# y turned, split and routed inside the attention groups instead of in a block behind them

## The diff under test

ScalarE writes each y into an order of three parts per head. Behind each chunk TensorE turns y into x^T, ScalarE takes that out of PSUM, and GpSimd splits it; the logits of a group are made in the next group, and those of the last one at the end. The store of the rows, their loading and the block `prepare` go. The first expert's weights are loaded at the start of the last group, cast on ScalarE behind its first chunk, and their low parts are made on GpSimd. Features stand in a new order, so each slice of w1 is loaded by six DMAs instead of one. Several tiles share memory, the norms stand at later rows of the inversion, and the folds are placed in three groups instead of five. The diff, cut:

```diff
-NORMS = (0, 1, 2, 3, 9, 10, 11, 12, 13, 14, 15, 16)
+NORMS = (8, 9, 10, 11, 22, 23, 24, 25, 26, 27, 28, 29)
...
+def feature_rows(a):
+
+    by_head = a.rearrange("(j h i d) m -> h i j d m", h=2, i=PARTS, d=D // PARTS)
+    for h in range(2):
+        for i in range(PARTS):
+            yield (2, HEADS[h], by_head[h, i]) if i == 2 else (h, HEADS[i], by_head[h, i])
...
+        square = gd[:].rearrange("q p t -> q (p t)")[:, 0:PAIRS * D].rearrange("q (p d) -> q p d", d=D)
...
-        y = sb("y", [128, PAIRS, D])
+        y = sb("y", [128, B, PARTS, QP * D // PARTS])
...
-        BODY = COMPOSE + 2 * (TURN + WIDE)
+        ORDER = [("keys", 0, TURN + WIDE), ("queries", 0, TURN + WIDE), ("keys", 1, TURN + WIDE)]
+        for g in range(GROUPS):
+            ORDER += [("compose", g, COMPOSE)] + [("logits", g - 1, 1)] * (g > 0) + [("x", (g, 0), 2)] + [("back", g - 1, 1)] * (g > 0) + [("x", (g, 1), 2)]
+            ORDER += [("queries", g + 1, TURN + WIDE)] * (g + 1 < GROUPS) + [("keys", g + 2, TURN + WIDE)] * (g + 2 < GROUPS)
+        ORDER += [("logits", GROUPS - 1, 1), ("back", GROUPS - 1, 1)]
+        AT = {(kind, g): sum(n for _, _, n in ORDER[:i]) for i, (kind, g, _) in enumerate(ORDER)}
...
-        FOLD_BODIES = 5
+        FOLD_BODIES = 3
...
                 if not nxt:
                     sp.wait_ge(upd_done, TURNS * g)
-                    sp.wait_ge(v3o_done, FC)
-                    for i in range(2):
-                        sp.wait_ge(v3o_stored[i], 16 * FC // 2)
-                    for i in range(K):
-                        rows = slice(i * 128, (i + 1) * 128)
-                        sp.dma_start(w1_raw[:, :, rows], w1[0, rows].rearrange("p (f m) -> p f m", m=128)
-                                     ).then_inc(w_loaded, 16)
-                    sp.dma_start(w2_raw, w2[0].rearrange("(f p) n -> p f n", p=128)).then_inc(w_loaded, 16)
-                for c in range(GROUP):
-                    if nxt and c == GROUP - 1:
-                        sp.wait_ge(resid_ready, TURNS * g + TURNS)
-                        load(v_in, g + 1, v_raw, v_loaded)
-                    for b in range(QUADS):
-                        sp.wait_ge(y_ready, TURNS * g + QUADS * c + b + 1)
-                        for h in range(2):
-                            sp.dma_start(x_out[h, g, c, b], y[h * HALF:(h + 1) * HALF, b * QP:(b + 1) * QP, :]
-                                         ).then_inc(y_stored[b], 16)
+                    sp.wait_ge(made, at_q(g) + TURN)
+                    sp.wait_ge(inv_ready, 2 * g + 2)
+                    for f in range(FC):
+                        for k, rows, src in feature_rows(w1[0][:, f * 128:(f + 1) * 128]):
+                            sp.dma_start(w_raw[rows, 0, f, k * 128:(k + 1) * 128], src).then_inc(w_loaded, 16)
+                    sp.dma_start(w_raw[:, 1], w2[0].rearrange("(f p) n -> p f n", p=128)).then_inc(w_loaded, 16)
+                if nxt:
+                    sp.wait_ge(resid_ready, TURNS * g + TURNS)
+                    load(v_in, g + 1, v_raw, v_loaded)
...
+            def split_x(g, c):
+                part = slice(c * B * CHUNK, (c + 1) * B * CHUNK)
+                pool.wait_ge(copied, AT["x", (g, c)] + 2)
+                if g == GROUPS - 1 and c == 0:
+                    for i in range(2):
+                        pool.wait_ge(v3o_stored[i], 16 * FC // 2)
+                pool.tensor_copy(x_hi[:, g, :, part], x_raw[:, g, :, part]).then_inc(x_high, 1)
+                pool.wait_ge(x_high, GROUP * g + c + 1)
+                pool.tensor_tensor(x_lo[:, g, :, part], x_raw[:, g, :, part], x_hi[:, g, :, part].bitcast(F32), ALU.subtract
+                                   ).then_inc(x_low, 1)
+
+            def split_w(i):
+                m, fs = i % 2, slice(i // 2 * 2, i // 2 * 2 + 2)
+                pool.wait_ge(w_high, i + 1)
+                pool.tensor_tensor(w_lo[:, m, fs], w_raw[:, m, fs], w_hi[:, m, fs].bitcast(F32), ALU.subtract).then_inc(w_low, 1)
 
...
+                if g > 0:
+                    split_x(g - 1, 1)
+                split_x(g, 0)
                 if nxt:
                     values(g + 1, 1 - par)
+                else:
+                    for i in range(FC):
+                        split_w(i)
+                    split_x(g, 1)
 
...
+            def take_x(g, c):
+                at, part = AT["x", (g, c)], slice(c * B * CHUNK, (c + 1) * B * CHUNK)
+                if g == 3 and c == 0:
+                    act.wait_ge(v3o_done, FC)
+                act.wait_ge(made, at + 1)
+                act.copy(x_raw[:, g, 0:2, part].rearrange("q k (b t) -> q b k t", b=B),
+                         prep_bank[at % 2][:].rearrange("q (b k t) -> q b k t", b=B, k=2)).then_inc(copied, 1)
+                act.wait_ge(made, at + 2)
+                act.copy(x_raw[:, g, 2, part], prep_bank[(at + 1) % 2][:, 0:B * CHUNK]).then_inc(copied, 1)
+
+            def take_logits(g):
+                at = AT["logits", g]
+                act.wait_ge(made, at + 1)
+                act.copy(logit_t[:], prep_bank[at % 2][0:E, :]).then_inc(copied, 1)
+
+            def take_back(g):
+                at = AT["back", g]
+                act.wait_ge(made, at + 1)
+                act.copy(shares[:, g * SUB:(g + 1) * SUB].rearrange("q s e -> q (s e)"), prep_bank[at % 2][:, 0:SUB * E]
+                         ).then_inc(copied, 1)
+
...
-                if nxt2:
-                    lengths(g + 2)
                 for c in range(GROUP):
                     take(g, (4 * c + 1, 4 * c + 2))
                     for done, out, ready in ((write_done, delta, write_ready), (y_done, y, y_ready)):
                         if out is y:
                             take(g, (4 * c + 3,))
+                            if c == 0 and g > 0:
+                                take_logits(g - 1)
                         for b in range(QUADS):
                             act.wait_ge(done, TURNS * g + QUADS * c + b + 1)
+                            src = banks[b][:, 0:QP * D]
                             if out is y:
-                                act.wait_ge(y_stored[b], 32 * (GROUP * g + c) + 1)
-                                dst = y[:, b * QP:(b + 1) * QP, :]
+                                act.copy(y[:, b].rearrange("q i (j d) -> q j i d", j=QP),
+                                         src.rearrange("q (j i d) -> q j i d", j=QP, i=PARTS)).then_inc(ready, 1)
                             else:
-                                dst = delta[:, b]
-                            act.copy(dst.rearrange("q p d -> q (p d)"), banks[b][:, 0:QP * D]).then_inc(ready, 1)
+                                act.copy(delta[:, b].rearrange("q p d -> q (p d)"), src).then_inc(ready, 1)
+                    if c == 0 and nxt2:
+                        lengths(g + 2)
                     take(g, (4 * c + 4,))
+                    take_x(g, c)
+                    if c == 0 and g > 0:
+                        take_back(g - 1)
+                    if c == 0 and not nxt:
+                        act.wait_ge(w_loaded, 16 * (2 * PARTS * FC + 1))
+                        for i in range(FC):
+                            m, fs = i % 2, slice(i // 2 * 2, i // 2 * 2 + 2)
+                            act.copy(w_hi[:, m, fs], w_raw[:, m, fs]).then_inc(w_high, 1)
                 if nxt:
                     queries(g + 1, g)
                 if nxt2:
                     keys(g + 2, par, g)
-
-            for b in range(QUADS):
-                act.sem_inc(y_stored[b], 1)
 
...
+            def turn_x(g, c):
+                at = AT["x", (g, c)]
+                pe.wait_ge(y_ready, TURNS * g + QUADS * c + QUADS)
+                out = bank(at, 0)
+                for b in range(B):
+                    mm = pe.transpose(out[:, b * 128:(b + 1) * 128], y[:, b, 0:2].rearrange("q i n -> q (i n)"), ident[:])
+                mm.then_inc(made, 1)
+                out = bank(at, 1)
+                for b in range(B):
+                    for head in HEADS:
+                        mm = pe.matmul(out[head, b * CHUNK:(b + 1) * CHUNK], y[head, b, 2], ident[head, head],
+                                       start=True, stop=True)
+                mm.then_inc(made, 1)
+
+            def logits(g):
+                out = bank(AT["logits", g], 0)
+                pe.wait_ge(gate_ready, 2)
+                pe.wait_ge(x_low, GROUP * g + GROUP)
+                for k in range(K):
+                    for w, x in ((gate_hi, x_hi), (gate_lo, x_hi), (gate_hi, x_lo)):
+                        mm = pe.matmul(out[:], w[:, k], x[:, g, k], start=(k == 0 and w is gate_hi and x is x_hi),
+                                       stop=(k == K - 1 and x is x_lo))
+                mm.then_inc(made, 1)
+
+            def back(g):
+                out = bank(AT["back", g], 0)
+                pe.wait_ge(copied, AT["logits", g] + 1)
+                for u in range(SUB):
```

(137 more changed lines are left out.)

150 lines of the change are left out of this document (10 added, 140 removed).

## The program it belongs to

```python
def _attn_ref(q, k, v, beta):                      # 4 x 8 heads, 768 steps, 48 features
    k_n = k / (np.linalg.norm(k, axis=-1, keepdims=True) + 1e-06)
    for t in range(S):
        kt, vt, bt = (k_n[:, :, t], v[:, :, t], beta[:, :, t, None])
        y[:, :, t] = np.einsum('bhd,bhde->bhe', q[:, :, t], state)
        v_old = np.einsum('bhde,bhd->bhe', state, kt)
        state = state + bt[:, :, :, None] * np.einsum('bhd,bhe->bhde', kt, vt - v_old)
    return y

def _moe_ref(x, w_gate, w1, w2):                   # x 3072 x 384, 8 experts, 1024 hidden
    logits = x @ w_gate
    P = np.exp(logits - logits.max())
    for _ in range(8):
        P /= P.sum(1, keepdims=True) + 1e-09
        P /= P.sum(0, keepdims=True) + 1e-09
        P *= N / E
    for e in range(E):
        out += P[:, e:e + 1] * (np.maximum(x @ w1[e], 0.0) @ w2[e])
    return out

def _moe2_ref(x, w1, w2, w3, w_out):
    return ((x @ w1) * (x @ w2) @ w3) @ w_out
```

## Baseline

| what | us |
|---|---|
| time, median of 3 runs | 2355.25 (2354.09 to 2358.32) |
| the profiled execution's own time | 2342.97 |
| its span | 2341.2 |
| TensorE busy | 2229.4 (95%) |
| VectorE busy | 684.7 (29%) |
| ScalarE busy | 517.8 (22%) |
| GpSimd busy | 464.6 (20%) |
| one 512-column matmul of the expert stage, mean | 0.39 |

### One profiled run, no edit

How to read it: one execution, slowest core, us unless ns; L and a number is a source line. 1 busy time by engine, 2 the same in 40 slices (tenths; PEclk the granted TensorE clock), 3 DMA queues, 4 the chain that set the end, 5 groups by cost and what they waited for, 6 DMA issues and landing times.

```text
span 2341.2 us, 41566 instructions
## 1 busy us (share of the span) xinstructions
PE 2229.4 (95%) x16566; PEld 1861.9 (80%) x16566; DVE 684.7 (29%) x1292; ACT 517.8 (22%) x953; POOL 464.6 (20%) x393
## 2 busy tenths in 40 slices
PE   4889897899999999999999999999999999999996
PEld 3777777678888888888888888888888888788885
DVE  6766552632122222222222222222222222311111
ACT  2333333311211121121121112112112111322221
POOL 1210011211311130141131113114103211422321
PEclk7787797999999999999999999999999999999998
DMA  9454434010110020020011002002000100100000
GB/s 151 81 91 74 73 53 128 33 47 9 33 35 9 8 63 6 9 63 9 4 35 37 9 8 59 9 9 63 9 4 29 43 9 4 54 14 14 14 20 20
DMA packets 210568, 84.38 MB, mean 36 GB/s; under 512 B 155184, under 2 KB 203312, under 8 KB 210480
## 3 DMA queue, kind: packets, MB, share of 16 engines
q1 hardware_dynamic: 208464, 78.35, 14.7%
q10 hardware_dynamic: 2016, 4.72, 0.6%
HBM read 71.94 MB, written 11.11 MB: 35 GB/s over the span
## 4 chain that ended last, share of the span: by engine, by line
PE 79%; issue 1%; DVE 1%; POOL 0%; DVEq 0%; ACT 0%; POOLq 0%; ACTq 0%
PE mbank L1070 33%; PE mbank L1084 33%; PE mbank L1241 9%; PE mbank L1256 4%; DVE sums L1008 0%; POOL early L928 0%; DVE early L992 0%; DVE h_lo L983 0%; DVE x_lo L1203 0%; ACT h_hi L957 0%; DVE stage L1219 0%; DVEq L707 0%; DVE sums L1011 0%; POOL sums L922 0%; POOL sums L916 0%
## 5 line engine op out<-in xcount | busy, mean ns | idle before, releaser
L983 DVE SCALAR_TENSOR_TENSOR h_lo<-mbank,h_hi 128x512 fp32r<-128x512 f32 x384 | 265.5, 692 | 962.4 <-ACT h_hi L957 962.3
L957 ACT ACTIVATE h_hi<-mbank 128x512 fp32r<-128x512 f32 x384 | 229.5, 598 | 1264.7 <-PE mbank L1070 1264.7
L1070 PE MATMUL mbank<-x_hi,w_hi 128*128 x1152 | 450.5, 391 | 12.6 <-DVE h_lo L983 11.1
L1070 PE MATMUL mbank<-x_hi,w_lo 128*128 x1152 | 449.9, 391 | 0.0
L1070 PE MATMUL mbank<-x_lo,w_hi 128*128 x1152 | 449.7, 390 | 0.0
L1084 PE MATMUL mbank<-h_hi,w_hi 128*128 128x512 f32 x1152 | 448.4, 389 | 0.0
L1084 PE MATMUL mbank<-h_hi,w_lo 128*128 128x512 f32 x1152 | 448.3, 389 | 0.0
L1084 PE MATMUL mbank<-h_lo,w_hi 128*128 128x512 f32 x1152 | 448.1, 389 | 0.0
L928 POOL TENSOR_TENSOR early<-early 128x512 f32 (+1 forms) x144 | 182.8, 1299 | 1119.2 <-DVE early L992 1092.6
L1070 PEld LDWEIGHTS mbank<-x_hi,w_hi 128*128 128x128 f32 x1152 | 217.1, 188 | 59.1 <-issue 14.0
L1070 PEld LDWEIGHTS mbank<-x_hi,w_lo 128*128 128x128 f32 x1152 | 217.5, 189 | 45.1
(11 more groups left out here) (135 smaller groups left out, 1828.7 us busy)
## 6 DMA issues: line engine op xcount, KB each, us to landing
stage<-in_moe_w_dram SPq DMA_DIRECT2D x128, 192.0 KB, 2.6
early<-p_rows SPq DMA_DIRECT2D x48, 256.0 KB, 3.2
k_pad<-in_k_dram SPq DMA_DIRECT2D x12, 384.0 KB, 7.0
k_rows<-in_k_dram SPq DMA_DIRECT2D x24, 192.0 KB, 4.8
q_pad<-in_q_dram SPq DMA_DIRECT2D x12, 384.0 KB, 6.8
v_raw<-in_v_dram SPq DMA_DIRECT2D x24, 192.0 KB, 4.4
x_rows<-y SPq DMA_DIRECT2D x96, 48.0 KB, 2.5
early<-x_rows SPq DMA_DIRECT2D x6, 768.0 KB, 5.9
```

The source lines that it names most:

```text
L957: act.activation(h_hi[:, f % RING], banks[f % 2][:], ACT.Relu).then_inc(high_h, 1)
L983: dve.scalar_tensor_tensor(h_lo[:, f % RING], banks[f % 2][:], 0.0, h_hi[:, f % RING].bitcast(F32), ALU.max, ALU.subtract).then_inc(low_h, 1)
L1070: mm = pe.matmul(banks[f % 2][:], w[:, f, rows], x[:, k, tile], start=first, stop=(k == K - 1 and x is xl))
```

## Forecast, written ahead of the run

TensorE was taken to bound the whole kernel, but no engine is full in the attention groups, where TensorE and VectorE wait in turn. 20 us won less 10 us lost gave 2345 us, range 2328 to 2361.

## On the chip

Run time went up by 0.8%.

The change makes the kernel slower: 2370.18 us against 2353.53 us (medians of nine runs each), a ratio of 1.008 with a 95% interval of 1.0062 to 1.0097.

The account below looks back on a forecast made before the run.

Parts of the forecast that it names:

- 20 us at the end of the attention: After the last group: nearly all of the 35.9 us preparation goes, a shorter tail stays, routing begins near 411 us, 20 us won.
- 10 us in its groups: In the attention groups: added TensorE work, splits and fold gaps, less what the moved norms give back, lose 10 us net.
- the six smaller DMAs per weight slice: In the expert stage: loading each weight slice by six DMAs stays hidden behind the expert matmuls, with no cost counted.
- the delay that the weight casts put on the second chunk: Last group: ScalarE's eight casts, 0.83 us each, run after the first chunk and push the second back some 2.5 us.
- GpSimd's subtractions for the weights: Tail of the last group: eight at an estimated 1.85 us, 15 us, ending near 402 us, before the last x split.
- The logits: In the groups: nine 512-column products, 3.5 us on TensorE; half of all added TensorE work on the path, 14 us.
- The turning of y: In the groups: four transposes and eight small products, 0.9 us a chunk on TensorE, half of added work on the path.
- The folds: In the groups: packed into three instead of five, they leave gaps in later ones; 4 us together with GpSimd's splits.
- GpSimd's splits of x: In the groups: they may slow VectorE; 4 us together with the gaps left by the folds.
- The norms: In the groups: moved behind the k and beta load that VectorE waits 17.3 us for, they give back about 8 us.
- The strongest case against my forecast: All moved TensorE work and GpSimd contention on the path, 30 us against 20, for 2365 us; slower had chance 0.16.

## Review

### Why the prediction was wrong

I forecast 2345 us, 10 us won: 20 us at the end of the attention, less 10 us in its groups. The change cost 17 us: some 13 us won at the end, 16 us lost in the groups, and 14 us lost behind them, where I had put nothing.

**The main cause is a wait for the first expert's shares, behind six times as many weight DMAs on the same queue.** The step that failed was the sentence that the six smaller DMAs per weight slice stay hidden behind the expert matmuls. I had looked at when the weights themselves are needed, and there it holds: behind the first expert TensorE is full in both kernels (busy for 300.0 us of the 300 from 660 to 960 us). I had not asked what else stands in that queue. SyncE issues in order, and the loads of the first expert's shares, without which VectorE cannot scale that expert's output, come behind four slices of the next expert's weights. 28 issues took 20.8 us where 8 had taken 5.0 us, VectorE waited 12.9 us for the shares, and the first scaling came 85.9 us after the start of routing instead of 72.0 us. The stretch from routing to the end grew by 15.2 us. Two runs show it from both sides: with the shares' loads put first in the changed kernel, 2356.1 us instead of 2370.2 us, a ratio to before of 1.0009 (0.999 to 1.0029); with six DMAs for a slice put into the kernel before and nothing else, 2363.2 us, a ratio of 1.0037 (1.0014 to 1.0059) and a 12.0 us wait at the same instruction. From routing to the end their traces took 1910.6 us, with the new attention ahead, and 1924.2 us, with the old one: that stretch follows the order of the queue and not the attention.

The Trainium skill, "DMA: Bandwidth & Descriptors", section "Rules for kernel authors", says that many small transfers should be joined into a large one, and that below 64 KB one pays mostly overhead. The traces agree as far as they go: the slices were cut from 192 KB to 32 KB each, and six issues of 32 KB held the queue 4.2 to 4.6 us where one of 192 KB had held it about 0.4 us. What was paid is the issuing queue's time.

**The end of the attention: 20 us forecast, 13 us won.** The mechanism was right: the rows no longer go out and back, and a shorter tail stays. From the last group's start to the start of routing it was 69.1 us, 70.2 us and 69.5 us in three traces with the old code, and 56.0 us and 55.8 us in two with the new. What I mis-sized was the delay that the weight casts put on the second chunk, 2.5 us in my sum: I had no term for the weights landing late. ScalarE waited 6.2 us for them, cast them for 6.0 us, and only then copied the second chunk's delta (its v less what the state gives for its keys), for which TensorE waited 8.92 us:

```profile
428.88 0.46 PE L744 MATMUL bank<-state,q_turned 48*64 48x48 f32 x4 [8.92 <-ACT delta L445]
```

```profile
440.08 0.82 POOL L289 CAST x_hi<-x_raw 128x768 fp32r<-128x768 f32 x1 [2.43 <-ACT x_raw L396]
```

So the path was not mine either. I had GpSimd's subtractions for the weights end last before the last split of x; they were done in time, and GpSimd waited 2.43 us for ScalarE's copy of the second chunk's x. Here too the queue is at work: SyncE issued the 48 small weight DMAs of that group over 27.5 us, and the large load of the second weight only behind them, at 415.7 us:

```profile
388.17 27.47 SPq L240 DMA_DIRECT2D w_raw<-in_moe_w_dram  x48
415.68 0.46 SPq L241 DMA_DIRECT2D w_raw<-in_moe_w_dram  x1
```

No run took these DMAs away, so what they cost is read from the trace alone.

**The groups: 10 us lost in my sum, about 16 in fact.** With the shares' wait taken out, the change still stands some 3 us above before at the medians (2356.1 against 2352.5 and 2353.5), and the end of the attention gives 13 us back; so groups 0 to 4 cost an estimated 16 us more (11 to 20 by the interval of that ratio). The traces say 21 us: 331.0 and 326.4 us with the new code, against 300.3, 309.7 and 313.7 us with the old. I named five terms:

- The logits, made for each group inside the next one. I put half of the added TensorE work on the path. Without the logits of five tiles the kernel took 2363.2 us, 7 us less than with them (ratios to before of 1.0042, 1.0022 to 1.0063, and 1.008, 1.0062 to 1.0097, which just touch). That is near half of the 14 to 17.5 us that they would cost in full (estimates made before the runs), as I had guessed.
- The turning of y. With only a quarter of its products besides, it took 2363.6 us: nothing more that can be measured. My half comes to some 4 us for the products taken out, which is about what these runs can still tell from nothing; so it was too much, or at the edge of that.
- The folds. I counted gaps in the later groups as part of a 4 us loss. Packed into three groups in the kernel before, they changed its time by a ratio of 1.0007 (0.9985 to 1.0029): none that can be measured, though 4 us would not be told from it.
- GpSimd's splits of x, the other part of those 4 us. Beside a split two of VectorE's instructions took 0.97 and 1.76 us instead of 0.42 us each, in every group, and VectorE's busy time over the five groups rose from 185.9 to 195.0 us. That is 9 us, more than the 4 us that I allowed for the splits and the folds together; whether it lies on the path isn't shown.
- The norms. I counted 8 us given back, since VectorE waited 17.3 us for the k and beta loads. That wait did go, but VectorE then waited 29.1 us for TensorE at the subtractions instead of 3.2 us. With the folds in three groups and the norms at their old rows, the first subtraction of groups 1 to 3 started 15.0, 14.0 and 13.4 us behind the group's start; in the changed kernel it was 13.9, 14.0 and 10.6 us. So in these traces some 4 us came forward, and the groups grew longer behind them. No run moved the norms alone.

Of the 16 us, some 7 are the logits, and about 9 us stay open, as uncertain as the 16. VectorE's 9 us beside the splits are of that size, but that is a likeness and no proof: ScalarE's copies and GpSimd's splits of x were in every run with the new code, and no run took them away.

**The range.** The strongest case against my forecast (2365 us) had all of the moved work on the path. The time came out near it, at 2370 us, but mainly for a cause that it did not contain, so that is luck. It also lies outside my range of 2328 to 2361 us, and I had given a slower time a chance of 0.16. The rows I worked from came from one quick execution of before (2342.97 us, 10 us under its kernel's median).

### What to carry to other kernels

When a transfer is cut into more pieces, look at everything that the same queue issues behind it, and not only at when the pieces are needed; issue first what is waited for first. Where engines wait for each other in turn, a wait taken away on one can come back as a wait for another: look for what it would wait for next before counting it as won. Size a stage from more than one execution where single ones spread by as much as the effect.

### What the runs showed of the hardware

Small DMAs are dear in the time of the queue that issues them: 48 issues took 27.5 us, 0.57 us each, and six in a row 4.2 to 4.6 us, 0.7 us each, while the data were 32 KB apiece; one issue of 192 KB held it about 0.4 us.

VectorE's instructions can take longer beside GpSimd's. Two of them on 252 elements a partition took 0.97 and 1.76 us while GpSimd split x, instead of 0.42 us each in the kernel before, in each of groups 0 to 4.

In groups 3 and 4, taking work from TensorE did not make the stretch shorter by that work. Without folds, these groups of the kernel before ran at a mean granted clock of 0.67 and 0.61 instead of 0.80 and 0.89, and group 4 took 47.9 us either way (49.6 us in another execution with folds); without logits and most of the turning the changed kernel's went from 0.73 and 0.71 to 0.67 and 0.64, and from 61.9 and 52.9 us to 60.6 and 52.8 us. A mean between 0.5 and 1 is a mixture of the two levels, 1.2 and 2.4 GHz: more of the group was run at the lower one. The Trainium skill, "TensorE: Matmul & The Clock Gate", section "What's actually happening", describes the slow level as the resting state, which activity lifts; that agrees with these rows.
